# Top-k routing by threshold search: two levels of 64 thresholds for three of 16, and 128 weight columns in its small products

**Trace summary.** The page is one execution under the profiler, slowest core; times in us unless marked ns, Lnnn a source line. Parts: engine busy times, 40 slices in busy tenths (PEclk is TensorE's granted clock), DMA queues, the critical chain, the costliest instruction groups (busy, mean ns, idle before and its releaser), DMA issues.

```text
span 923.0 us, 18910 instructions
## 1 busy us (share of the span) xinstructions
PE 863.5 (94%) x6955; PEld 780.7 (85%) x6955; DVE 493.3 (53%) x1759; ACT 414.2 (45%) x1178; POOL 433.5 (47%) x442
## 2 busy tenths in 40 slices
PE   3679999999999999999999999949999999999995
PEld 2578888889888998888998898836988899999995
DVE  4756657666555666666665633255665555611111
ACT  5856455554444544555445322104243444555531
POOL 5588433323333232333324122207657687799741
PEclk9999999999999999999999999966999999999998
DMA  6344111111111110111100001015445354566501
GB/s 198 116 148 132 36 58 35 35 42 35 41 36 35 42 24 29 59 35 58 35 19 23 2 1 40 1 44 189 155 118 176 124 180 135 171 188 195 166 32 35
DMA packets 35500, 74.37 MB, mean 81 GB/s; under 512 B 4816, under 2 KB 5072, under 8 KB 35408
## 3 DMA queue, kind: packets, MB, share of 16 engines
q1 hardware_dynamic: 31088, 62.79, 21.4%
q0 software_dynamic: 3072, 9.44, 3.3%
q10 hardware_dynamic: 1248, 0.92, 0.3%
HBM read 63.70 MB, written 9.44 MB: 79 GB/s over the span
## 4 chain that ended last, share of the span: by engine, by line
PE 85%; DVE 8%; issue 2%; POOL 2%; ACT 2%; DMA 1%; ACTq 0%; DVEq 0%; POOLq 0%
PE bank L589 20%; PE bank L576 20%; PE bank L702 11%; PE bank L719 11%; PE bank L555 6%; PE bank L544 4%; PE bank L531 3%; PE bank L627 3%; PE bank L604 1%; PE bank L683 1%; DVE prob L894 1%; DVE hot L1014 1%; PE bank L671 1%; DVE prob L882 1%; DMA w_raw<-moe_w_out 1%
## 5 line engine op out<-in xcount | busy, mean ns | idle before, releaser
L1078 POOL TENSOR_TENSOR h_lo<-hid,h_hi 128x256 fp32r<-128x256 f32 x144 | 106.2, 738 | 317.1 <-ACT h_hi L777 317.0
L777 ACT ACTIVATE h_hi<-hid 128x256 fp32r<-128x256 f32 x144 | 60.0, 417 | 262.6 <-PE bank L589 252.1
L1050 POOL TENSOR_TENSOR w_lo<-ew_stage,w_hi 128x512 fp32r<-128x512 f32 x126 | 158.4, 1287 | 23.7 <-ACT w_hi L814 23.2
L915 DVE TENSOR_SCALAR hid<-bank,alpha 128x256 f32<-128x256 f32 x144 | 69.3, 482 | 147.7 <-PE bank L576 145.6
L589 PE MATMUL bank<-wo_hi,h_hi 128*128 128x512 f32 x288 | 114.2, 397 | 0.0
L589 PE MATMUL bank<-wo_hi,h_lo 128*128 128x512 f32 x288 | 113.5, 394 | 0.0
L589 PE MATMUL bank<-wo_lo,h_hi 128*128 128x512 f32 x288 | 112.7, 391 | 0.0
L576 PE MATMUL bank<-x_hi,wi_hi 128*128 128x256 f32 x576 | 94.7, 287 | 0.0
L576 PE MATMUL bank<-x_lo,wi_hi 128*128 128x256 f32 x576 | 92.9, 284 | 0.0
L576 PE MATMUL bank<-x_hi,wi_lo 128*128 128x256 f32 x576 | 92.7, 283 | 0.0
L576 PEld LDWEIGHTS bank<-x_hi,wi_hi 128*128 128x128 f32 x576 | 85.1, 190 | 7.9
(11 more groups left out here) (144 smaller groups left out, 1921.5 us busy)
## 6 DMA issues: line engine op xcount, KB each, us to landing
ew_stage<-moe_w SPq DMA_DIRECT2D x64, 512.0 KB, 3.8
raw<-qkv SPq DMA_DIRECT2D x40, 384.0 KB, 3.0
y_rows<-w_raw SPq DMA_DIRECT2D x18, 256.0 KB, 2.0
w_raw<-moe_w_in SPq DMA_DIRECT2D x16, 256.0 KB, 3.4
w_raw<-moe_w_out SPq DMA_DIRECT2D x16, 256.0 KB, 2.8
bias<-c_bias ACTq DMA_DIRECT2D x1, 768.0 KB, 5.7
xg<-y_rows,tok_idx POOLq DMA_INDIRECT x24
result<-o_row,tok_idx POOLq DMA_INDIRECT x24, 3.3
```

Of the source, the lines that this page charges most:

```text
L777: s.activation(h_hi[:, n % 2, :], hid[:, n % 2, :], ACT.Copy).then_inc(h_hi_done, 1)
L915: step(v.tensor_scalar(hid[:, k, :], h, 0.0, alpha[:, f:f + 1], ALU.min, ALU.mult))
L1050: eng.tensor_sub(half_of(w1_lo, w2_lo, n, h), ew_stage[:, n % NSTAGE, h * D:(h + 1) * D], half_of(w1_hi, w2_hi, n, h)).then_inc(signal, 1)
L1078: g.tensor_sub(h_lo[:, n % 2, :], hid[:, n % 2, :], h_hi[:, n % 2, :]).then_inc(h_lo_done, 1)
```

**Old kernel.**

| what | value |
|---|---|
| median of 3 runs | 927.6 us |
| the profiled execution: its time / its span | 924.76 us / 923.0 us |
| share of the chain that ended last: TensorE / VectorE | 85% / 8% |
| on that chain, the counts (L627) | 3% |
| TensorE busy, 720 to 760 us | 39.60 of 40 us, granted clock 1.00 |
| VectorE busy, 720 to 760 us | 21.54 of 40 us |
| TensorE busy, 598 to 624 us (round 0) | 13.66 of 26 us, granted clock 0.63 |

**Reference program.**

```python
def _moe2_ref(x, w_gate, w1, w2):
    N, D = x.shape                # 2304, 512
    E = w_gate.shape[1]           # 8
    cap = N // E                  # 288
    logits = x @ w_gate
    order = np.argsort(-logits.flatten())
    ...
    for idx in order:
        tok, e = (int(idx) // E, int(idx) % E)
        if assigned[tok] >= 0 or counts[e] >= cap:
            continue
        assigned[tok] = e
        counts[e] += 1
    ...
    for e in range(E):
        mask = assigned == e
        h = np.maximum(x[mask] @ w1[e], 0.0)
        out[mask] = h @ w2[e]
    return out
```

**Modification.** The lower twelve bits of the key are searched in two levels of 64 thresholds (6 bits each) in place of three of 16 (4 bits each), so a search has six levels and not seven. In the rounds from 1 on, each count loads 128 columns as weights: its own 32 or 64 and those that follow in memory, of the tile's rest and of the next tile; the results of the surplus rows aren't read. The token products do this in every round, 96 slots of their own and 32 that follow. One spare tile at the end of "reach" and of "hot" is zeroed for that, and the wait for the second half is moved ahead by one matmul.

```diff
-LOW_SHIFTS = [8, 4, 0]
+LOW_SHIFTS = [6, 0]
...
-FANS = [32] * NHIGH + [16] * len(LOW_SHIFTS)
+FANS = [32] * NHIGH + [64] * len(LOW_SHIFTS)
...
-        reach = sb("reach", [P, TT, FAN], bf16, top)
+        reach = sb("reach", [P, TT + P // FAN - 1, FAN], bf16, top)
...
-        hot = sb("hot", [P, TT, SLOTS], bf16, top)
+        hot = sb("hot", [P, TT + 1, SLOTS], bf16, top)
...
-        cnt = lambda lev: bank[7][:FANS[lev], 504:504 + E]
-        reached, thr, pos = bank[6][:, 8:8 + E], bank[6][:, 32:32 + FAN], bank[6][:, 64:64 + 2 * TT]
-        tok = bank[6][:SLOTS, 112:112 + 2 * SG]
+        cnt = lambda lev, rows: bank[7][:rows, 504:504 + E]
+        reach_at = lambda i: reach[:, :, :].rearrange("p t n -> p (t n)")[:, i * FAN:i * FAN + P]
+        hot_at = lambda i: hot[:, :, :].rearrange("p t n -> p (t n)")[:, i * SLOTS:i * SLOTS + P]
+        reached, thr, pos = bank[6][:, 8:8 + E], bank[6][:, 256:256 + FAN], bank[6][:, 64:64 + 2 * TT]
+        tok = bank[6][:, 112:112 + 2 * SG]
...
                 if stage == "count":
                     (lev,), fan = more, FANS[more[0]]
+                    wide = k > 0
                     for i in range(TT):
-                        if i % (TT // 2) == 0:
-                            t.wait_ge(r_reach, 2 * (k * LEVELS + lev) + 2 * i // TT + 1)
-                        done = t.matmul(cnt(lev), reach[:, i, :fan], chosen[:, i, :], start=i == 0, stop=i == TT - 1)
+                        if i in (0, TT // 2 - (P // FAN - 1 if wide else 0)):
+                            t.wait_ge(r_reach, 2 * (k * LEVELS + lev) + (i > 0) + 1)
+                        done = t.matmul(cnt(lev, P if wide else fan), reach_at(i) if wide else reach[:, i, :fan],
+                                        chosen[:, i, :], start=i == 0, stop=i == TT - 1)
...
                 elif stage == "place":
                     for i in range(TT):
-                        if i % (TT // 2) == 0:
-                            t.wait_ge(r_hot, 2 * k + 2 * i // TT + 1)
-                        done = t.matmul(tok, hot[:, i, :], hot_tok[:, i, :, :].rearrange("p g c -> p (g c)"),
+                        if i in (0, TT // 2 - 1):
+                            t.wait_ge(r_hot, 2 * k + (i > 0) + 1)
+                        done = t.matmul(tok, hot_at(i), hot_tok[:, i, :, :].rearrange("p g c -> p (g c)"),
                                         start=i == 0, stop=i == TT - 1)
...
                 if stage == "label":
                     if k == 0:
+                        v.memset(reach[:, TT:, :], 0.0)
+                        v.memset(hot[:, TT:, :], 0.0)
                         v.wait_ge(dve_own, at["tables"])
```

More of the change, by code:

```diff
@@ L43 @@
 RING = 2 * CHUNK
-LEVELS_AT = np.cumsum([0, FANS[0], FANS[NHIGH], 2 * TT]).tolist()
+LEVELS_AT = np.cumsum([0, FANS[0], FANS[NHIGH]]).tolist()
 PLACE_AT = np.cumsum([0, SLOTS, TT, SG, 1]).tolist()
@@ L430, in build @@
         key, key_lo = key.bitcast(i32), key_lo.bitcast(i32)
-        c_hi, c_lo, c_one = (levels_c[:, i:j] for i, j in zip(LEVELS_AT, LEVELS_AT[1:]))
+        c_hi, c_lo = (levels_c[:, i:j] for i, j in zip(LEVELS_AT, LEVELS_AT[1:]))
         slot_no, tile_at, group_no, row_no = (place_c[:, i:j] for i, j in zip(PLACE_AT, PLACE_AT[1:]))
@@ L921, in mlp @@
                     v.tensor_copy(first_lo, c_lo)
-                    made(v.tensor_copy(one_row, c_one), "tables")
+                    made(v.memset(one_row, 1.0), "tables")
                 elif stage == "gate_end":
@@ L970, in experts @@
                     v.wait_ge(r_count, k * LEVELS + lev + 1)
-                    v.tensor_scalar((full_e if lev < LEVELS - 1 else full_last)[:fan, :], cnt(lev), CAP - 0.5, None, ALU.is_ge, ALU.max,
+                    v.tensor_scalar((full_e if lev < LEVELS - 1 else full_last)[:fan, :], cnt(lev, fan), CAP - 0.5, None, ALU.is_ge, ALU.max,
                                     accum_out=full[:fan, lev:lev + 1]).then_inc(r_full, 1)
@@ L1017, in experts @@
                     v.wait_ge(r_tok, k + 1)
-                    v.tensor_reduce(tok_idx[:, k, :], tok.rearrange("p (g c) -> p g c", c=2), AX.X, ALU.add).then_inc(r_idx, 1)
+                    v.tensor_reduce(tok_idx[:, k, :], tok[:SLOTS, :].rearrange("p (g c) -> p g c", c=2), AX.X, ALU.add).then_inc(r_idx, 1)
                 elif stage == "split_e" and split_on_dve(2 * k + more[0] + 1) > split_on_dve(2 * k + more[0]):
@@ L1201, in constants @@
     levels = np.concatenate([np.arange(FANS[0]) * 2.0 ** HIGH_SHIFTS[0] - 2.0 ** 31,
-                             np.arange(FANS[NHIGH]) * 2.0 ** LOW_SHIFTS[0], np.ones(2 * TT)])
+                             np.arange(FANS[NHIGH]) * 2.0 ** LOW_SHIFTS[0]])
     place = np.zeros((P, PLACE_AT[-1]), np.float32)
```

**Effect.** The kernel now needs 0.64% less time.

The changed kernel takes 919.26 us (median of 14 runs, 916.54 to 924.24) against 925.61 us for the kernel before (14 runs beside them): a ratio of 0.9936 with a 95% interval of 0.992 to 0.9952, so 5.9 us less by the ratio (4.4 to 7.4 us). The 927.6 us that stood ahead of the forecast are the median of three runs; 925.61 us is that of 14. The profiled execution spans 916.0 us (923.0 us before). From the first count to TensorE's last instruction it went from 606.46 to 912.51 us before, 306.05 us, and from 607.27 to 905.49 us after, 298.22 us. From the first transposition of the second-last expert's tokens (819.24 and 812.17 us) to that end both take 93.3 us: all of the difference arises ahead of that transposition.

The account below looks back on a forecast made before the run. TensorE was taken to bound the expert part after the first expert's choice; -3.6 - 2.3 + 0.4 + 3.0 = -2.5 us gave 925.1 us, a little less for shorter threshold sums: 924.8 us, 8 in 10 between 920.5 and 928.5 us.

Parts of the forecast that it names:

- the counts already go at 26 ns, so 128 columns win nothing there: Counts beside experts: 128 columns were to save no time, only keep 64 thresholds from costing more.
- The removed level: Experts 1 to 6: one low level less each, count about 0.5 us plus threshold products about 0.1 us; 3.6 us saved.
- The token products: Token products at 128 columns for 96: 26 ns each for 44, 0.32 us less for each of seven experts, 2.3 us.
- The waits for wide comparisons: Low counts beside experts: TensorE waits for two wide comparisons, 0.25 us for each of twelve low levels, 3 us added.
- The comparison itself: VectorE's comparison of 576 elements: about 745 ns, from 301 ns for 144 and 449 ns for 288.
- such a low half: An expert's low half in VectorE's hand would make the low-count wait longer than about 0.2 us.
- Expert 0's round: Nothing hides the comparison there: a low level of 2.45 us for 1.51, two for three, 0.4 us more.

**Why the prediction was wrong.**

The side was right and the size was not: 924.8 us were forecast, 2.8 us under the 927.6 us known then, in a range of 920.5 to 928.5 us, and the kernel came to 919.26 us, 5.9 us less than before by the ratio (4.4 to 7.4 us).

**The main cause of the gain is that the weights of the counts have all 128 columns.** Two kernels with two levels of 64, and token products of 96 columns, show it: with counts of 32 and 64 columns one took 926.44 us, a ratio to the kernel before of 0.9995 (0.9978 to 1.0011), and with counts of 128 columns the other took 920.84 us, 0.9942 (0.9922 to 0.9962): 4.9 us less by the ratios, with intervals apart. Besides the columns only the wait for the second half differs, by one matmul. From the start of the matmul ahead to the start of the matmul behind, the 36 counts of the rounds of experts 1 to 6 add up to 35.56 us in the one and to 30.91 us in the other, 4.6 us less; 2.5 us of that lie in the 24 counts of 32 thresholds, the rest in the twelve of 64. So the missing level alone, at narrow weights, wins nothing that can be seen. With the 128 columns alone, at three levels of 16, the kernel took 923.19 us, a ratio of 0.9962 (0.9945 to 0.9979). With 112 of the same columns, and all else as changed, it took 938.99 us, and 933.24 us in its fastest run, whose clock was near that of the changed kernel: full 128 are needed.

**The step that failed: "the counts already go at 26 ns, so 128 columns win nothing there".** It took the steps within a group of 18 for the cost of the group. The steps are indeed 26 ns at 16, 32 and 128 columns. But between the expert's matmuls, 32 columns make the count start 0.22 us after the matmul ahead, and 128 columns 0.14 us; and the next matmul starts 0.54 us after the count against 0.46 us. From the expert matmul ahead to the products behind, with the same four expert matmuls in it, 1.26 us became 1.08 us. The first three counts of expert 1's round, with no expert matmuls beside them, got no cheaper (4.4 us before, 4.8 after); for the other 33 it is 33 x 0.18 = 5.9 us, where the sum had zero. By columns, 18 counts are busy 0.61 us at 32, 0.73 at 64, 1.05 at 112 and again 0.61 at 128. The Trainium skill, "TensorE: Matmul & The Clock Gate", section "Weight-path perf modes — Fast Weight Load (FWL) and DoubleRow", says that the fast load of weights is on when there are 128 of them and the type isn't FP32; the trace agrees, 1.05 us at 112 bf16 columns against 0.61 us at 128. No run shows why a group of 32 columns changes over to its neighbours more slowly than one of 128. The size could be read in the profile before: 0.17 us pass between an expert's weight load and the first narrow load, and 0.07 us ahead of the 128-column load of the threshold products, among the same expert matmuls.

**The removed level was sized a little low.** It was taken as 0.6 us each. With that start and end counted it is 1.26 less four expert matmuls of 0.13 us, and 0.07 us for the products: 0.8 us, 4.8 us in six rounds and not 3.6.

**The token products were sized right and were not on the path.** Eighteen went from 0.93 to 0.61 us, as forecast, for 2.3 us in sum. With them alone back at 96 columns the kernel took 920.84 us, 1.6 us more by the medians and 0.6 us by the ratios, which the intervals don't separate. From the token products to the next round's first count it was 2.87 us with 96 columns and 2.86 us with 128: VectorE's labelling and first comparison set it.

**The waits for wide comparisons were sized too low.** The comparison itself was right: 745 ns had been expected for 576 elements, 751 were measured. For the waits 3 us had been expected, 0.25 us for each of twelve low counts. As idle time TensorE shows 2.95 us at the first low count of three of the six rounds, 2.03 ahead of it and 0.92 between its halves. That the two numbers are so near is luck: counted from start to start, as the gain is, a count that meets no wait takes 0.60 us from the matmul ahead to the matmul behind, these three take 1.80 to 1.96 us and the second low count takes 0.80 to 0.82 us in every round. That is 5.4 us over twelve counts, 0.45 us each. The kernel before shows no wait at its low counts in these rounds. By the rows, what sets the three long ones is the order on VectorE, where an expert's low half, waiting 1.21 to 1.27 us for ScalarE, stands ahead of the comparison; no run changed that order. The forecast had named such a low half, and not the wait for ScalarE in front of it. With one more step ahead of each low count the waits moved to other places (1.93 us for the low half of x in one of them), and the kernel took 921.99 us.

**Other waits** changed too, which the sum had not: those over 0.1 us for VectorE's expert tiles (the low halves of x and of the hidden layer) grew from 1.9 to 3.8 us after 640 us, and those for its one-hot tiles fell from 2.2 to 0.9 us.

**Expert 0's round** was put 0.4 us longer and became 0.85 us longer: from the low part of the keys to the first look at the winner 4.78 us before (613.29 to 618.07) and 5.63 us after (614.10 to 619.73). A low level had been put at 2.45 us and lasts 2.70 us: at that round's granted clock of 0.50 its count of 64 columns takes 1.29 us, where one of 16 columns took 0.62, and the comparison ahead of it 0.77 us, where one took 0.31. How the 2.45 us were divided the forecast does not say.

With what the traces show in place of the forecast, -5.9 - 4.8 - 0.6 + 5.4 + 1.9 - 1.3 + 0.85 = -4.5 us, where 5.9 were measured. The sum is worked out from rows, not measured term by term, and it leaves out the clock: the kernel before ran at half clock for a stretch that the kernel after doesn't have, worth 1.7 us in these two profiles. The same 0.18 us for 42 counts would make the widths alone worth 7.6 us, and they measured 3.5: there too the first count of each round waits for VectorE, and the 42 counts together became 3.5 us cheaper, not 7.6. How the remainder divides stays open. The widths and the levels together also brought more (5.9 us) than the sum of the two apart (3.5 + 0.5 us), but the three intervals overlap too far to call that shown.

**What to carry to other kernels.**

A group of small matmuls between large ones costs what lies between the starts of its neighbours, not its own steps: look at the idle time ahead of the first weight load. Where bf16 weights are narrower than 128 columns and the tile's neighbours in memory can be read along, loading all 128 can be cheaper than loading 32, 64 or 112; the surplus rows take room in the tile of the results and, here, no time. A wider comparison also costs its wait where the engine that makes it has other work queued ahead: look at what stands in front of it, and what that waits for. A search with fewer, wider levels moves work from TensorE to VectorE; it pays only if VectorE's wider comparisons stay hidden, and here, at narrow weights, it won nothing that could be seen.

**What the runs showed of the hardware.**

112 weight columns are dearer than 128: 18 matmuls of 8 moving columns took 1.05 us with 112 and 0.61 us with 128. At a granted clock of 1.00 the cost rises with the columns (0.61, 0.73, 0.93, 1.05 us at 32, 64, 96, 112; the one at 96 has 6 moving columns) and falls back at 128.

Nor had the clock been in the sum. Behind waits of TensorE the granted clock fell to 0.5 in some places, and not in others. Windows of 2 us, with TensorE's, the weight loads' and the other engines' busy time, then the granted clock; first the kernel before, where TensorE had stood 0.72 and 0.40 us for the one-hot tiles, then the kernel after, where it stood 1.17 us for the low half of x:

```profile
708.00:710.00 2.00, 0.95 (x14) 0.68 (x11) 2.00 (x4) 1.23 (x3) 1.70 (x2) 1.00 0.52 188
710.00:712.00 2.00, 1.93 (x16) 1.93 (x17) 1.93 (x12) 0.00 (x0) 0.00 (x0) 0.70 0.49 166
712.00:714.00 2.00, 2.00 (x14) 1.76 (x13) 1.56 (x6) 0.00 (x0) 0.65 (x1) 0.50 0.47 182
714.00:716.00 2.00, 1.16 (x24) 0.85 (x23) 1.07 (x5) 1.34 (x3) 1.39 (x3) 0.94 0.33 98
```

```profile
712.00:714.00 2.00, 0.83 (x12) 0.64 (x9) 1.62 (x4) 1.23 (x3) 2.00 (x3) 1.00 0.33 51
714.00:716.00 2.00, 2.00 (x33) 1.86 (x34) 0.18 (x3) 0.00 (x0) 1.73 (x2) 1.00 0.62 232
```

At 0.5, the lower of the two levels (1.2 of 2.4 GHz), four expert matmuls take 1.16 us and not 0.69. The kernel before went through 1.7 us worth of full clock less in these windows, 2 x (0.30 + 0.50 + 0.06); in the profile after no window of 2 us between 640 and 900 us is granted under 0.97. Over all runs the median granted clock was 0.968 before (25 runs), 0.972 with the whole change (14), 0.969 with the widths alone (10) and 0.967 with the levels alone (10), so a part of the differences goes with the clock; whether the change causes that through the places of its waits was not tried. The gain is not the clock alone: of runs granted 0.970 to 0.972, seven of the kernel before have a median of 926.11 us and seven of the changed kernel 919.03 us; of those granted 0.966 to 0.969, ten have 926.4 us and four 922.0 us. These runs before were made beside the variants and not beside the changed kernel, so a difference of sessions (927.1 and 925.61 us for the kernel before) is in them.
